# Scoring the tile of both heads with products of 64 rows, two at a time in the array's row groups

## The chip, the cores and the metric

The kernel runs on one core of a Trainium2 chip. The metric is the device time of one execution in microseconds. The engines: PE multiplies (its weight loads, PEld, are shown apart), DVE (vector), ACT (scalar) and POOL work on tiles in SBUF and PSUM, SP issues transfers.

## The reference

Attention over 4 batches of 8 heads, with the queries averaged in twos (576 queries, 1152 keys, head size 64); then a soft mixture of 8 small experts; then a layer with `h - tanh(h)`. Only the attention is touched.

```python
q_pool = q.reshape(B, H, S // 2, 2, D).mean(axis=3)
scores = scale * np.matmul(q_pool, k.transpose(0, 1, 3, 2))
scores = scores - np.max(scores, axis=-1, keepdims=True)
attn = np.exp(scores)
attn = attn / (np.sum(attn, axis=-1, keepdims=True) + 1e-09)
return np.matmul(attn, v).astype(np.float32)
...
x = _moe_ref(x=x, **moe_kwargs)
return _moe2_ref(x=x, **moe2_kwargs)
```

## The kernel before, in words

The 32 heads are worked in 16 pairs. A pair's keys and queries are transposed on PE and then split, each value into a high part in the short format (fp32r) and the low rest. `kT[:, h, :]` holds for head h its high part on one half of the 128 partitions and its low part on the other: the high part of head 0 on rows 0 to 63, that of head 1 on rows 64 to 127 (`HALF`). `qT_hi` and `qT_lo` hold the high and low parts of the queries on both halves. One product of 128 rows so gives q times (k high + k low), and two products, one with `qT_hi` and one with `qT_lo`, give the score.

Each head has 576 queries: four tiles of 128 and a rest of 64. The two rests make one tile, `MIX`, the fifth of nine. Its first 64 columns of the stationary are head 0 and the other 64 head 1; the columns of the other head are zero. It takes four products in each chunk of keys instead of two (both heads `a`, high and low). The chunks are of 512, 512 and 128 keys, each in its PSUM bank (c = 0, 1, 2).

A pair has twelve steps, written out in `SEQ`: nine tiles (T), the queries' transposes of the next pair (Q), those of the keys (K), and an empty one (E). In a step PE does, in this order: the transposes of the probabilities of the tile two steps back, chunks 0 and 1 (`prob_chunk`); the scores of this step's tile, chunks 0 and 1 (`fill(0)`, `fill(1)`); the transposes of chunk 2 of the tile two steps back, for which it waits until DVE has copied chunk 1 out (`second_evac`); the scores of chunk 2; and a piece of the product with V (`pv`). `MIX` is step 5, K is step 6.

DVE does in a step, in this order: the large copy of the transposed probabilities (chunk 1, L454, then `second_evac`), two minima over the 512 columns of banks 0 and 1 (L537; each waits for its count of `scores_full`), the small copy of chunk 2 (L454), and the last minimum (L542), which gives ACT the bias of the exponential (L590). PE signals `scores_full` once for each chunk.

Of the kernel before, what the change touches and what calls it, by code (L numbers as in the profile page):

```python
# [10 lines left out]
P = 128  # L11
# [6 lines left out]
def attention(nc, dram, sizes, sb, x, ident, rep, rep_ready, rep_step, early, prefetch):  # L18
# [5 lines left out]
    QT = SQ // P  # L24
    QR = SQ - QT * P
    TILES = 2 * QT + 1
    CHUNK = [(0, 4), (4, 8), (8, 9)]
# [5 lines left out]
    MIX = (None, QT)  # L33
# [23 lines left out]
    with ExitStack() as ctx:  # L57
        def sem(name):
            return ctx.enter_context(nc.semaphore(name))
# [31 lines left out]
        zeroed, ident_ready = sem("zeroed"), sem("ident_ready")  # L91
        k_copied, k_high, k_low, q_sum = sem("k_copied"), sem("k_high"), sem("k_low"), sem("q_sum")
        first_kh, first_kl, first_qh, first_ql = sem("first_kh"), sem("first_kl"), sem("first_qh"), sem("first_ql")
        part_done = sem("part_done")
        scores_full, neg_done, exp_done = sem("scores_full"), sem("neg_done"), sem("exp_done")
        ktr_full, qtr_full, q_evac, q_high, q_low = (
            sem("ktr_full"), sem("qtr_full"), sem("q_evac"), sem("q_high"), sem("q_low"))
# [107 lines left out]
        HALF = (slice(0, D), slice(D, P))  # L205
# [63 lines left out]
        def slot_banks(s):  # L269
            return ps[:, 3 * (s % 2):3 * (s % 2) + 3, :]  # L270
# [39 lines left out]
        @block.tensor  # L310
        def _(pe):
            def transposes(kind, n, banks, c):

                if kind == "K":
                    if c == 0:
                        pe.wait_ge(k_in, n * 32 + 32)
                    for m in range(*CHUNK[c]):
                        at = (m - CHUNK[c][0]) * P
                        last = nc.tensor.transpose(banks[:, c, at:at + P], k_nat[:, m].rearrange("p h d -> p (h d)"), ident[:])
                    if c == 2:  # L320
                        last.then_inc(ktr_full, 1)
                elif c == 0:
                    pe.wait_ge(q_sum, n * 2 + 2)
                    for t in range(QT):
                        nc.tensor.transpose(banks[:, 1, t * P:(t + 1) * P], q_both[:, t].rearrange("p h d -> p (h d)"), ident[:])
                elif c == 1:
                    nc.tensor.transpose(banks[:, 0, BANK - P:BANK], q_both_r[:].rearrange("p h d -> p (h d)"), ident[:])
                else:
                    nc.tensor.transpose(banks[:, 2, 0:P], q_both_r[:].rearrange("p h d -> p (h d)"), ident[:]).then_inc(qtr_full, 1)

            def scores(par, j, banks, c):

                h, t = TILE[j]
                if h is None:
                    parts = [(qT[par][:, QT * P + QR * a:QT * P + QR * a + P], a) for qT in (qT_hi, qT_lo) for a in range(2)]
                else:
                    col = h * B_TILES + t * P
                    parts = [(qT[par][:, col:col + P], h) for qT in (qT_hi, qT_lo)]
                k0, k1 = CHUNK[c][0] * P, CHUNK[c][1] * P
                for n, (stationary, a) in enumerate(parts):  # L340
                    last = nc.tensor.matmul(banks[:, c, 0:k1 - k0], stationary, kT[par][:, a, k0:k1],  # L341
                                            start=(n == 0), stop=(n == len(parts) - 1))
                last.then_inc(scores_full, 1)

            def prob_chunk(p, par, j, s, c, out_before):

                tau = p * TILES + j
                if c == 0:
                    wait(pe, exp_done, tau + 1)
                    wait(pe, first_evac, tau)  # L350
                    if out_before is not None:
                        wait(pe, out_evac, out_before)
                elif c == 2:
                    wait(pe, second_evac, tau + 1)
                src = prob[prob_index(par, j)]
                for kt in range(*CHUNK[c]):
                    last = nc.tensor.transpose(block_at(s, kt), src[:, kt * P:(kt + 1) * P], ident[:])  # L357
                last.then_inc(ptr_full, 1)

            def pv(p, par, g, lo, hi):  # L360
                if lo == hi:
                    return
                n = GN[g]
                if lo == 0:
                    pe.wait_ge(v_in[par], (p // 2) * 16 + 16)
                    wait(pe, pv_evac, p * 2 + g)

                    tiles = p * TILES + (G0 if g == 0 else TILES)
                    wait(pe, first_evac, tiles)
                    wait(pe, second_evac, tiles)  # L370
                    wait(pe, third_evac, tiles)
                for m in range(lo, hi):
                    kt, h = PV_ORDER[m]
                    last = nc.tensor.matmul(ps[64 * h:64 * h + D, VBANK, 0:n], v_nat[par][:, h, kt, :], probT[g][:, kt, h, :],  # L374
                                            start=(kt == 0), stop=(kt == KT - 1))
                if hi == len(PV_ORDER):
                    last.then_inc(pv_done, 1)

            def out_chunk(p, g, tiles_before):
                pe.wait_ge(pv_evac, p * 2 + g + 1)  # L380
                wait(pe, first_evac, tiles_before)
                wait(pe, out_evac, p * 2 + g)
                for n in range(2):
                    last = nc.tensor.transpose(ps[:, TBANK, n * P:(n + 1) * P], outT[g][:, n * P:(n + 1) * P], ident[:])
                if GN[g] > 2 * P:
                    last = nc.tensor.transpose(ps[0:QR, TBANK, 2 * P:3 * P], outT[g][:, 2 * P:2 * P + QR], ident[:])
                last.then_inc(otr_full, 1)

            pe.wait_ge(zeroed, 4)
            pe.wait_ge(ident_ready, 1)  # L390
            for kind, s in (("K", -2), ("Q", -1)):
                for c in range(NCH):
                    transposes(kind, 0, slot_banks(s), c)

            def body(p, par, first, last):
                for s in steps_of(last):
                    t2 = job_at(s, 2, first, last)
                    tile2 = t2 if t2 and t2[0] == "T" else None
                    job = job_at(s, 0, first, last)
                    if job and job[0] == "E":  # L400
                        job = None

                    def fill(c):
                        if job[0] == "T":
                            scores(par, job[1], slot_banks(s), c)
                        else:
                            transposes(job[0], p + 1, slot_banks(s), c)

                    if tile2:
                        _, j, back = tile2  # L410
                        out_before = None
                        for g in range(2):
                            for b in range(3):
                                so = OUT_STEP[g] - STEPS * b
                                if s - 3 <= so < s:
                                    out_before = (p - b) * 2 + g + 1
                        for c in (0, 1):
                            prob_chunk(p - back, par ^ back, j, s, c, out_before)
                    for g in range(2):
                        for b in (0, 1):  # L420
                            if OUT_STEP[g] == s + STEPS * b and not (b and first):
                                done = [k for k in range(s + 1) if job_at(k, 2, first, last) and job_at(k, 2, first, last)[0] == "T"]
                                jj = job_at(done[-1], 2, first, last)
                                out_chunk(p - b, g, (p - jj[2]) * TILES + jj[1] + 1)
                    if job:
                        slot_free(pe, p, s, first, last)
                        if job == ("T", 0, 0):
                            if first:
                                pe.wait_ge(first_kl, 2)
                                pe.wait_ge(first_ql, 4)  # L430
                                pe.wait_ge(zeroed, 8)
                            wait(pe, k_low, p * 2)
                            wait(pe, q_low, p * 4)
                        fill(0)
                        fill(1)
                    if tile2:
                        prob_chunk(p - back, par ^ back, j, s, 2, None)
                    if job:
                        fill(2)
                    for g, b, (lo, hi) in groups_at(s, PV_STEPS, first, last):  # L440
                        pv(p - b, par ^ b, g, lo, hi)
            over_pairs(pe, body)
# [897 lines left out]
```

## Time and profile before

| | us |
|---|---|
| median of 3 runs | 929.97 (928.39 to 932.89) |
| the profiled execution | 928.98 |
| its span | 927.1 |
| PE busy | 859.4 (93%) |
| DVE busy | 559.1 (60%) |
| ACT busy | 474.4 (51%) |
| POOL busy | 432.7 (47%) |

The span is what lies between the first and the last instruction of the profiled execution; the time holds about 2 us more around it. A product is busy from its start to its modelled end, and products overlap in the array, so the share of PE is no measure of how densely it is fed: the steps from one start to the next are.

### The profile page before, as it was taken

What the parts mean: (1) busy time and instruction counts of PE and PEld (TensorE: products, weight loads), DVE (VectorE), ACT (ScalarE), POOL (GpSimd) and SP (SyncE); (2) the same over time, 40 slices, a digit from 0 to 9 for tenths busy, and PEclk for the clock granted to TensorE, in tenths of its full rate; (3) what the DMA queues carried; (4) which work ended last, traced back from release to release, by engine and by line L of the source; (5) the groups of instructions that cost most, each with busy time, mean ns of one, the idle gap of its engine ahead of it and who ended that gap; (6) DMA issues with size and microseconds to landing.
All of it is one profiled execution on the core that took longest, in us unless ns stands there. A gap on an engine that the chain in (4) does not pass through costs nothing. (4 is left out here: it accounts for less than half of the span.)

```text
span 927.1 us, 16086 instructions
## 1 busy us (share of the span) xinstructions
PE 859.4 (93%) x5499; PEld 622.0 (67%) x5499; DVE 559.1 (60%) x1165; ACT 474.4 (51%) x683; POOL 432.7 (47%) x277
## 2 busy tenths in 40 slices
PE   4899999999999999999999999878769999999998
PEld 3676776776666767766766766544225888888886
DVE  4676676676676666766666766350007666666763
ACT  3555455555555555555554554321009666666662
POOL 2845746746647548448448440000008644333343
PEclk9999999999999999999999999989879999999999
DMA  5443303303203113023033043408991000000000
GB/s 133 158 107 81 81 2 80 73 6 79 52 27 79 31 48 79 14 65 79 0 79 79 1 164 136 182 1 321 398 402 59 24 24 23 23 23 23 23 16 29
DMA packets 84208, 76.53 MB, mean 83 GB/s; under 512 B 42448, under 2 KB 62928, under 8 KB 83664
## 3 DMA queue, kind: packets, MB, share of 16 engines
q1 hardware_dynamic: 84176, 76.11, 26.0%
q8 instruction: 20, 0.33, 0.1%
q14 instruction: 12, 0.10, 0.0%
HBM read 71.37 MB, written 4.72 MB: 82 GB/s over the span
## 5 line engine op out<-in xcount | busy, mean ns | idle before, releaser
L590 ACT ACTIVATE prob<-ps,neg_max 128x1152 f32<-128x1152 f32 x144 | 175.4, 1218 | 75.7 <-DVE spare L542 75.7
L357 PE MATMUL ps<-ident,prob 128*128 128x128 f32 x1296 | 201.6, 283 | 10.6 <-ACT prob L590 7.8
L537 DVE TENSOR_REDUCE part_neg<-ps 128x1 f32<-128x512 f32 x288 | 186.2, 683 | 27.1 <-PE ps L341 26.7
L357 PEld LDWEIGHTS ps<-ident,prob 128*128 128x128 f32 x1296 | 143.3, 140 | 83.2 <-issue 36.6
L454 DVE COPY probT<-ps 128x512 f32<-128x512 f32 (+1 forms) x256 | 124.4, 486 | 120.1 <-PE ps L357 108.8
L341 PE MATMUL ps<-kT,qT_hi 128*128 128x512 f32 (+1 forms) x480 | 176.4, 385 | 6.1 <-DVE qT_lo L477 6.1
L601 ACT ACTIVATE probT<-ps 128x512 f32<-128x512 f32 x144 | 86.2, 599 | 158.3 <-PE ps L357 156.5
L374 PE MATMUL ps<-probT,v_nat 128*64 128x256 f32 (+1 forms) x1152 | 163.7, 415 | 1.1 <-DVE probT L452 1.0
L341 PE MATMUL ps<-kT,qT_lo 128*128 128x512 f32 (+1 forms) x480 | 159.7, 356 | 0.0
L217 POOL TENSOR_TENSOR qT_hi<-q_raw,ones 64x576 fp32r<-64x576 f32 x60 | 68.6, 1143 | 171.0 <-PE ps L341 144.2
L341 PEld LDWEIGHTS ps<-kT,qT_hi 128*128 128x128 f32 x480 | 94.3, 202 | 22.4 <-issue 12.2
L374 PEld LDWEIGHTS ps<-probT,v_nat 128*64 128x64 f32 x1152 | 73.7, 136 | 48.9 <-issue 8.7
L1057 PE MATMUL ps<-w_hi,g_even 128*128 128x512 f32 x320 | 102.6, 392 | 2.2 <-POOL g_even L1141 2.0
L341 PEld LDWEIGHTS ps<-kT,qT_lo 128*128 128x128 f32 x480 | 90.7, 192 | 10.1
L223 POOL TENSOR_TENSOR qT_lo<-q_raw,qT_hi 64x576 fp32r<-64x576 f32 x60 | 84.6, 1411 | 4.7
L1057 PE MATMUL ps<-w_hi,g_odd 128*128 128x512 f32 x256 | 81.7, 390 | 0.0
L235 POOL TENSOR_TENSOR kT<-k_raw,kT 64x1152 fp32r<-64x1152 f32 x30 | 79.4, 2646 | 2.3
L1141 POOL TENSOR_TENSOR g_even<-slot,g_even 128x1024 fp32r<-128x1024 f32 x20 | 48.2, 2411 | 58.0 <-ACT g_even L1102 58.0
L231 POOL TENSOR_TENSOR kT<-k_raw,ones 64x1152 fp32r<-64x1152 f32 x30 | 63.1, 2104 | 20.3 <-ACT k_raw L555 19.1
L1057 PEld LDWEIGHTS ps<-w_hi,g_even 128*128 128x128 f32 x320 | 60.1, 188 | 15.7 <-POOL g_even L1141 3.1
L1115 ACT ACTIVATE slot<-ps 128x1024 f32<-128x1024 f32 x36 | 37.0, 1029 | 64.6 <-PE ps L1041 64.6
L1180 DVE SCALAR_TENSOR_TENSOR slot<-slot,ps 128x1024 f32<-128x1024 f32 x36 | 44.0, 1222 | 38.6 <-ACT ps L1117 38.5
(140 smaller groups left out, 1050.6 us busy)
## 6 DMA issues: line engine op xcount, KB each, us to landing
slot<-in_moe_w SPq DMA_DIRECT2D x16, 2048.0 KB, 13.4
k_nat<-in_k SPq DMA_DIRECT2D x32, 288.0 KB, 4.2
v_nat<-in_v SPq DMA_DIRECT2D x16, 576.0 KB, 4.7
q_nat<-in_q SPq DMA_DIRECT2D x32, 256.0 KB, 4.3
out<-res SPq DMA_DIRECT2D x18, 256.0 KB, 2.0
slot<-in_moe_w_in SPq DMA_DIRECT2D x2, 2048.0 KB, 21.5
slot<-in_moe_w_out SPq DMA_DIRECT2D x8, 512.0 KB, 17.1
q_nat_r<-in_q SPq DMA_DIRECT2D x32, 64.0 KB, 3.8
```

The source lines that it names most:

```text
L217: pool.tensor_tensor(qT_hi[par][half, at], q_raw[HALF[h], Q_FROM[h]:Q_FROM[h] + SQ], ones[HALF[h], :].broadcast_to([D, SQ]), ALU.mult).the ...
L223: pool.tensor_tensor(qT_lo[par][half, at], q_raw[HALF[h], Q_FROM[h]:Q_FROM[h] + SQ], qT_hi[par][HALF[h], at].bitcast(F32), ALU.subtract).t ...
L231: pool.tensor_tensor(kT[par][HALF[h], h, :], k_raw[HALF[h], :], ones[HALF[h], :].broadcast_to([D, S]), ALU.mult).then_inc(k_high, 1)
L235: pool.tensor_tensor(kT[par][HALF[1 - h], h, :], k_raw[HALF[h], :], kT[par][HALF[h], h, :].bitcast(F32), ALU.subtract).then_inc(k_low, 1)
L341: last = nc.tensor.matmul(banks[:, c, 0:k1 - k0], stationary, kT[par][:, a, k0:k1], start=(n == 0), stop=(n == len(parts) - 1))
L357: last = nc.tensor.transpose(block_at(s, kt), src[:, kt * P:(kt + 1) * P], ident[:])
L374: last = nc.tensor.matmul(ps[64 * h:64 * h + D, VBANK, 0:n], v_nat[par][:, h, kt, :], probT[g][:, kt, h, :], start=(kt == 0), stop=(kt == ...
L454: return eng_copy(probT[g][:, k0:k1, h, col:col + P], src.rearrange("p (c q) -> p c q", c=n))
L537: nc.vector.tensor_reduce(part[:, c:c + 1], slot_banks(s)[:, c, :], AX.X, ALU.min).then_inc(part_done, 1)
L590: nc.scalar.activation(prob[prob_index(par, n)][:], slot_row(s), ACT.Exp, bias=neg_max[:, n:n + 1], scale=-1.0, accum_out=sums).then_inc(e ...
L601: evac_chunk(lambda d, s_: nc.scalar.activation(d, s_, ACT.Copy), s, j, 0).then_inc(first_evac, 1)
L1057: last = nc.tensor.matmul(ps[:, 2 * HB + i, :], a[par][:, ft * CW + i * P:ft * CW + (i + 1) * P], w(ft), start=(ft == 0 and k == 0), stop= ...
```

## The change

In the tile `MIX` chunks 0 and 1 are no longer filled one after the other. First come the four high products of 128 rows. Then the low part of q meets only k's high part: four products of 64 rows, on rows 0 to 63 for head 0 and on rows 64 to 127 for head 1, in two pairs. In a pair the two heads write two different banks, and in the second pair they have changed banks. Between the pairs PE waits for a new semaphore, `mix_low`, that the last product of the first pair counts. The product of q low and k low is left out in these two chunks. `scores_full` is raised by 2 behind the last product, where it was raised by 1 behind each chunk. Chunk 2 is as before.

```diff
-        part_done = sem("part_done")
+        part_done, mix_low = sem("part_done"), sem("mix_low")
...
+            def mix_scores(p, par, banks):
+
+                def stationary(qT, a):
+                    return qT[par][:, QT * P + QR * a:QT * P + QR * a + P]
+
+                def keys(a, c):
+                    return kT[par][:, a, CHUNK[c][0] * P:CHUNK[c][1] * P]
+
+                for c in range(2):
+                    for a in range(2):
+                        nc.tensor.matmul(banks[:, c, :], stationary(qT_hi, a), keys(a, c), start=(a == 0), stop=False)
+                for n in range(2):
+                    if n == 1:
+                        pe.wait_ge(mix_low, p + 1)
+                    for a in range(2):
+                        c = a ^ n
+                        last = nc.tensor.matmul(banks[:, c, :], stationary(qT_lo, a)[HALF[a], :], keys(a, c)[HALF[a], :], start=False, stop=(n == 1))
+                    if n == 0:
+                        last.then_inc(mix_low, 1)
+                last.then_inc(scores_full, 2)
...
-                        fill(0)
-                        fill(1)
+                        if job[0] == "T" and TILE[job[1]] == MIX:
+                            mix_scores(p, par, slot_banks(s))
+                        else:
+                            fill(0)
+                            fill(1)
```

In PE's queue of the kernel before, this is step 5 of a pair and the start of step 6; `ps` is PSUM, `prob` the probabilities, and the words in brackets are the semaphores that a row waits for.

```order
L341 MATMUL ps<-kT_72,qT_hi_74 128x512 [waits exp_done]
L341 MATMUL ps<-kT_72,qT_hi_74 128x512
L341 MATMUL ps<-kT_72,qT_lo_76 128x512 x2
L341 MATMUL ps<-kT_72,qT_hi_74 128x512 x2
L341 MATMUL ps<-kT_72,qT_lo_76 128x512 x2
L357 MATMUL ps<-ident,prob_79 128x128 [waits second_evac]
L341 MATMUL ps<-kT_72,qT_hi_74 128x128 x2
L341 MATMUL ps<-kT_72,qT_lo_76 128x128 x2
L357 MATMUL ps<-ident,prob_80 128x128 [waits first_evac,exp_done]
L357 MATMUL ps<-ident,prob_80 128x128 x7
L319 MATMUL ps<-ident,k_nat 128x128 [waits k_in,exp_done]
```

The same place in the changed kernel (the lines behind the new function have moved by 21 or more, so L357 is now L378):

```order
L355 MATMUL ps<-kT_72,qT_hi_74 128x512 [waits exp_done]
L355 MATMUL ps<-kT_72,qT_hi_74 128x512 x3
L361 MATMUL ps<-kT_72,qT_lo_76 128x512 x2
L361 MATMUL ps<-kT_72,qT_lo_76 128x512 [waits mix_low]
L361 MATMUL ps<-kT_72,qT_lo_76 128x512
L378 MATMUL ps<-ident,prob_79 128x128 [waits second_evac]
L341 MATMUL ps<-kT_72,qT_hi_74 128x128 x2
L341 MATMUL ps<-kT_72,qT_lo_76 128x128 x2
L378 MATMUL ps<-ident,prob_80 128x128 [waits first_evac,exp_done]
L378 MATMUL ps<-ident,prob_80 128x128 x7
L319 MATMUL ps<-ident,k_nat 128x128 [waits k_in,exp_done]
```

The eight products stay eight; the four high ones stand together, the four low ones behind them, and a wait stands before the third low one. Those of L361 have 64 rows.

DVE's queue at this place has the same rows in the same order in both kernels; this is that of the kernel before, from the large copy of step 5 to that of step 6.

```order
L454 COPY probT_81<-ps 128x4x128 [waits ptr_full]
L537 TENSOR_REDUCE part_neg<-ps 128x1 [waits scores_full,neg_done]
L537 TENSOR_REDUCE part_neg<-ps 128x1 [waits scores_full]
L454 COPY probT_81<-ps 128x128 [waits scores_full,ptr_full]
L542 TENSOR_SCALAR spare,neg_max<-ps,part_neg 128x128 [waits part_done,scores_full]
L454 COPY probT_81<-ps 128x4x128 [waits ptr_full]
```

No row moved: what changes is that both rows of L537 now find their count of `scores_full` reached by one signal.

## Rows read from the trace of the kernel before

**Rows 1.** The page: busy us, share of the span, instructions.

```profile
PE 859.4 (93%) x5499; PEld 622.0 (67%) x5499; DVE 559.1 (60%) x1165; ACT 474.4 (51%) x683; POOL 432.7 (47%) x277
```

**Rows 2.** Windows, 38 to 607 us: length, then busy us of each engine, clock, DMA.

```profile
38.00:607.00 569.00, 546.55 (x3748) 389.42 (x3749) 370.71 (x922) 295.21 (x483) 310.49 (x201) 1.00 0.25 72
```

**Rows 3.** Timeline, the mixed tile in pair 8: start us, us, engine, line, operands [idle before].

```profile
313.53 0.71 PE L341 MATMUL ps<-kT,qT_hi 128*128 128x512 f32 x2
...
314.08 0.62 PE L341 MATMUL ps<-kT,qT_lo 128*128 128x512 f32 x2
...
314.54 0.63 PE L341 MATMUL ps<-kT,qT_hi 128*128 128x512 f32 x2
...
314.74 0.69 DVE L537 TENSOR_REDUCE part_neg<-ps 128x1 f32<-128x512 f32 x1
...
315.00 0.62 PE L341 MATMUL ps<-kT,qT_lo 128*128 128x512 f32 x2
...
315.46 0.27 PE L357 MATMUL ps<-ident,prob 128*128 128x128 f32 x1
...
315.67 0.69 DVE L537 TENSOR_REDUCE part_neg<-ps 128x1 f32<-128x512 f32 x1 [0.23 <-PE ps L341]
...
316.27 0.28 DVE L454 COPY probT<-ps 128x128 f32<-128x128 f32 x1
...
316.50 0.41 DVE L542 TENSOR_SCALAR_CACHE_REDUCE spare<-ps,part_neg 128x128 f32<-128x128 f32 x1
...
316.87 1.04 PE L319 MATMUL ps<-ident,k_nat 128*128 128x128 f32 x8
...
317.07 0.69 DVE L454 COPY probT<-ps 128x512 f32<-128x512 f32 x1 [0.15 <-PE ps L357]
...
317.13 1.21 ACT L590 ACTIVATE prob<-ps,neg_max 128x1152 f32<-128x1152 f32 x1
...
317.82 0.33 PE L357 MATMUL ps<-ident,prob 128*128 128x128 f32 x1
...
317.98 0.27 PE L319 MATMUL ps<-ident,k_nat 128*128 128x128 f32 x1
...
318.19 1.08 PE L374 MATMUL ps<-probT,v_nat 128*64 128x256 f32 x8
...
318.23 0.20 ACT L590 ACTIVATION_READ_ACCUMULATOR prob<-ps,neg_max 128x1 f32 x1
...
319.20 1.09 PE L357 MATMUL ps<-ident,prob 128*128 128x128 f32 x8
```

**Rows 4.** Timeline of PE, the first two products of an ordinary tile.

```profile
302.42 0.48 PE L341 MATMUL ps<-kT,qT_hi 128*128 128x512 f32 x1
302.73 0.39 PE L341 MATMUL ps<-kT,qT_lo 128*128 128x512 f32 x1
```

**Rows 5.** Timeline, the first PV products; and line L374: ns min/median/max.

```profile
318.18 0.20 PEld L374 LDWEIGHTS ps<-probT,v_nat 128*64 128x64 f32 x4 [0.17 <-issue]
318.19 0.44 PE L374 MATMUL ps<-probT,v_nat 128*64 128x256 f32 x2
...
L374 PE MATMUL ps<-probT,v_nat x8: 379/379/430, 318.2 to 318.9; 128*64 128x256 f32 x8
```

**Rows 6.** Timeline of DVE, the large copy of step 6 in pairs 0 and 14.

```profile
33.53 0.69 DVE L454 COPY probT<-ps 128x512 f32<-128x512 f32 x1 [0.17 <-PE ps L357]
...
530.64 0.69 DVE L454 COPY probT<-ps 128x512 f32<-128x512 f32 x1 [0.19 <-PE ps L357]
```

**Rows 7.** Timelines of POOL and PE, pair 8: the last split, the next pair's first product.

```profile
325.96 5.37 POOL L235 TENSOR_TENSOR kT<-k_raw,kT 64x1152 fp32r<-64x1152 f32 x2
...
334.43 0.48 PE L341 MATMUL ps<-kT,qT_hi 128*128 128x512 f32 x1
```

**Rows 8.** The chain that ended last, one piece; and a window of 10 us.

```profile
647.61 16.74 DMA slot<-in_moe_w
...
660.00:670.00 10.00, 5.97 (x50) 2.02 (x46) 0.19 (x1) 0.38 (x1) 0.00 (x0) 0.66 1.04 398
```

## The prediction

> **What bounds the kernel now.** I read the page's busy shares first, then one long window over the middle of attention, then the timeline of the slot in which the tile of both heads is scored, then the same slot in the other pairs, and last the chain and the clock in the expert layers.
>
> The page says PE is busy for 93% of the span [rows 1], and in the stretch from 38 to 607 us, where nearly all sixteen pairs lie, PE is busy 546.55 of 569.00 us and DVE 370.71 [rows 2]. The first reading is that PE bounds attention, and that any matmul saved is time saved. That is too coarse here. What counts is who comes last at PE's waits just behind the changed block, and the timeline of one pair shows it [rows 3].
>
> Call M the start of the block, 313.53. Eight products of 512 columns fill it, and the next PE instruction, the transpose of L357, starts at 315.46, M+1.93. The products follow at 0.23 us each (314.08 to 314.54 is two of them, 0.46), and one product lasts 0.39 to 0.40 us from start to end; the first behind a change of operand kind lasts 0.48 and is followed after 0.31 [rows 4]. So the four high products start at M, +0.31, +0.54 and +0.78.
>
> DVE then reduces the two banks. The first reduction starts at M+1.21 as soon as DVE is free, while PE is still on the second bank. The second starts at M+2.14 (315.67), 0.05 behind the end of the last product (315.00+0.62 = 315.62): it waits for PE. Behind it in DVE's queue stand, back to back: the small probT copy at 316.27 (0.60 after the second reduction), the min of L542 at 316.50, and the large probT copy at 317.07, which had waited 0.15 for PE, so DVE was free at 316.92. That last copy ends at 317.76, and PE's transpose of L357 starts at 317.82, 0.06 later: PE's K transposes before it (L319) start at 316.87, seven steps of 0.11 and one more put the next instruction at 317.75. So in this slot DVE, not PE, comes last, with 0.15 us of room. It is so in all sixteen pairs: the room is 0.15 or 0.16 in pairs 2 to 13 and 0.17 to 0.19 in pairs 0, 1, 14 and 15 (two of these four are shown) [rows 6].
>
> **The change, part by part.** Outside this block the order is the same on every engine.
>
> 1. PE's own work. Four low products of 128 rows become four of 64 rows, each pair in two row groups and two banks. If a pair runs at once, PE streams six lengths of 0.23 instead of eight: 0.46 us less per pair, 7.4 us in 16.
>
> 2. The change of tiling. Nothing before uses row groups, but PV uses column tiles of 64 columns, and the change into them can be read: the last K transpose starts at 317.98, lasts 0.27, and the first PV product starts at 318.19 [rows 3], 0.21 later where transposes otherwise follow at 0.11 (the eight at 316.87 take 1.04, less 0.27, over seven steps). That is 0.10 us more; put differently, the next starts only 0.06 before the end of the one before, where products of one kind start 0.17 before it. I take 0.10 for the row mode, in and out; its ends are 0 and the full separation in step 5. The Trainium skill says in "TensorEngine Tiling (Array Packing)", Key Properties, that a change of tiling mode drains TensorE; it has no figure, and the column case here agrees with 0.10.
>
> 3. Whether a pair runs at once. The two first PV products, in two column groups, both lie within one row of 0.44 us with 0.43 for a single one, so they start within 0.01 [rows 5]. I take the same for row groups. The first of a mode or behind a wait pays its weight load: 0.48 instead of 0.40 for 128 columns [rows 4]; I take 0.50 for each pair.
>
> 4. The new wait. Pair two may not start until pair one has ended, since each bank gets both. PE waits for its own last product. Behind it in PE's queue stand the second pair, the small transpose of L357, the scores of chunk 2 and the transposes of step 6; DVE's two reductions wait for the second pair, and ACT's exponential for DVE. The latency of a release is 0.05 to 0.06 (the reduction 0.05 behind the product, PE 0.06 behind the copy [rows 3]).
>
> The block then reads: fourth high product ends at M+1.18, pair one starts at +1.12, ends at +1.62, pair two starts at +1.67, ends at +2.17, and the next PE instruction starts at about +2.10 against +1.93. So PE's own path is already 0.17 longer, 2.7 us in 16: the wait and two changes of mode eat more than the two products saved.
>
> 5. The release of DVE, which is what decides. The first bank's signal is now given with the second's, behind the very last product. The first reduction can start at M+2.17+0.05 = +2.22 instead of +1.21, the second follows after 0.60, the small copy after another 0.60: M+3.42 instead of M+2.74. That is 0.68 us later on DVE; min and large copy follow as before, so the large copy starts 0.68-0.15 = 0.53 later, and with it PE's transpose at 317.82. PE's own delay of 0.17 is hidden under that.
>
> Does it hold behind this point? What follows in the next slots waits for PE (the PV block, L357 at 319.20), so it shifts whole. The exponential of this tile (317.13, and its sum at 318.23 for 0.20) ends at 318.43; 0.68 later is 319.11, and PE wants it at 319.20+0.53, so no second wait. Pool's splitting ends at 331.33, and the next pair's first product, which needs it, starts at 334.43 [rows 7]: 3 us of room, and its start moves along. Nothing between pairs gives time back, since PE is released by its own followers. In the expert layers the chain goes over weight transfers that are issued behind attention's end, such as the one at 647.61 of 16.74 us [rows 8]; they shift too.
>
> Sum: 16 × 0.53 = 8.5 us. The profiled execution took 928.98 (span 927.1); with 8.5 it is 937.5. The median of the runs is 929.97, 0.99 above it, which gives 938.5.
>
> **Bounds of the unknown terms.** Cheap end: mode change 0 (pair one at +1.01), no weight load shown (0.40), release 0.05: pair one ends at +1.41, pair two at +1.86, reduction at +1.91, small copy at +3.11: 0.37-0.15 = 0.22 a pair, 3.5 us. Even with no wait at all (last product starts at +1.24, ends at +1.64, small copy at +2.89) the delay is 0.15, just the room: zero. Because DVE comes last, the saved products cannot show. Dear end: the row groups do not overlap. Each pair then takes 0.23 more, which puts 0.46 on the 0.53: 0.99 × 16 = 15.8 us. If the four even ran apart at 0.50 each (last end +3.17) it would be 1.53 × 16 = 24.5 us. I take 0.53, nearest to the column-tile rows.
>
> **Rivals.**
> - Faster. PE's queue is the bound and DVE's delay is taken up, because the reductions turn out shorter than their spacing or PE's transpose does not need the late copy at that point. It would have to hold in the slot of L357 at 317.82. With the cheap end's block the next PE instruction starts at 1.86-0.17 = +1.69, 0.24 earlier: 3.8 us in 16, 926.2. With the products alone, no wait and no change of mode, 7.4 us, 922.6. It decides only where that copy is not awaited, and the last product ends before M+2.00, so that PE goes on before +1.93. For it speaks only the 93% of PE; against it the 0.06 between copy and transpose in the rows. The Trainium skill, "TensorEngine Tiling (Array Packing)", Theoretical Speedup and When to Use Tiling, gives up to a factor of 2 for contractions of 64 or less; applied to the low products alone that is these 7.4 us, and the trace's order behind the block speaks against it.
> - No change. The cheap end: 0 to 0.29 a pair, that is up to 4.6 us, about 933.5. For it: no row shows the row mode, and its change may cost less than the column mode's.
> - The change doesn't do what it says: the two row groups run one after the other, 15.8 us, 945.8; at worst 24.5, 954.5. For it: rows of fp32r products on 64 rows are nowhere in the trace. Against: the column pairs run at once.
>
> **How the numbers follow.** About 0.5% or 4.7 us is what a measurement of this kernel tells from none. The forecast (3.5 to 12 us, with 0.02 of its chance below 4.7) gets 0.64, the cheap case 0.11, the serial case 0.15, the worst 0.05, the faster one 0.05. Slower by over 0.5%: 0.62+0.15+0.05 = 0.82; within: 0.11+0.02 = 0.13; faster: 0.05. The forecast's own range is 933.5 to 942; the range reaches from 933 (leaving the faster case and most of the small ones) to 948 (serial case and 2 us for the clock, which stands at 0.66 in a stretch of the expert layers [rows 8] and whose dips may fall otherwise when all is shifted).
>
> **What would show it.** In the profile after: the mixed block's transposes start at M+2.1 or so; the first reduction of that tile is released by PE at about M+2.2, with the second right behind it; PE's transpose of the third chunk in the next slot starts about 0.5 later, behind DVE's copy; the distance of this block from that of the next pair grows by 0.5; a pair of low products starts within 0.02 us. Wrong would be: no PE wait for DVE in that slot, low products spaced at 0.23 inside a pair, or a gain in PE's step that reaches the next pair.

## The result

| | median us | runs |
|---|---|---|
| before | 929.50 | 8 |
| changed | 935.46 (934.78 to 936.57) | 8 |

The ratio of the changed kernel to the kernel before is 1.006, 95% interval 1.0042 to 1.0078: slower by 6.0 us, where 8.5 were forecast. The profiled execution took 935.52 with a span of 933.6, 6.5 more than before [rows 1].

The page of the changed kernel, busy us, share and instructions by engine:

```profile
PE 863.6 (93%) x5499; PEld 615.3 (66%) x5499; DVE 556.3 (60%) x1165; ACT 475.9 (51%) x683; POOL 432.2 (46%) x277
```

PE's busy time grew by 4.2 us although 32 product lengths of 0.23 were to be saved: the shares say nothing of the cause. The timeline of the changed block does. It answers row for row to [rows 3]; M is now 317.19. Columns: start us, us, engine, line, operands, and the idle time before the row.

```profile
317.19 1.17 PE L355 MATMUL ps<-kT,qT_hi 128*128 128x512 f32 x4
...
318.29 1.06 PE L361 MATMUL ps<-kT,qT_lo 64*128 64x512 f32 x4
318.85 0.19 PEld L361 LDWEIGHTS ps<-kT,qT_lo 64*128 64x128 f32 x2 [0.38 <-PE ps L361]
...
319.29 0.33 PE L378 MATMUL ps<-ident,prob 128*128 128x128 f32 x1
...
319.40 1.29 DVE L561 TENSOR_REDUCE part_neg<-ps 128x1 f32<-128x512 f32 x2 [1.02 <-PE ps L361]
...
320.60 0.28 DVE L478 COPY probT<-ps 128x128 f32<-128x128 f32 x1
...
320.75 1.04 PE L319 MATMUL ps<-ident,k_nat 128*128 128x128 f32 x8
320.83 0.41 DVE L566 TENSOR_SCALAR_CACHE_REDUCE spare<-ps,part_neg 128x128 f32<-128x128 f32 x1
321.16 0.08 DVE L566 DVE_READ_ACCUMULATOR spare<-ps,part_neg 128x1 f32 x1
321.16 0.69 DVE L478 COPY probT<-ps 128x512 f32<-128x512 f32 x1
...
321.90 0.33 PE L378 MATMUL ps<-ident,prob 128*128 128x128 f32 x1
...
322.27 1.08 PE L395 MATMUL ps<-probT,v_nat 128*64 128x256 f32 x8
...
323.29 1.09 PE L378 MATMUL ps<-ident,prob 128*128 128x128 f32 x8
```

PE goes on at M+2.10 (319.29), the reductions start at +2.21 (319.40), back to back, after 1.02 us in which DVE waited for PE. The small copy starts at +3.41 (320.60), the large one at +3.97 (321.16), and PE's small transpose at +4.71 (321.90) instead of +4.29. PE had been ready for it earlier: the eight K transposes start at 320.75, so that the next could follow at 321.63; it waits 0.27, where the kernel before waited 0.07 (317.82 instead of 317.75 [rows 3]). From there on all is shifted by 0.42 to 0.43: the V products start at +5.08 instead of +4.66, L378 at +6.10 instead of +5.67.

Do the two products of a pair run at once? A narrow window on the first pair, and then the durations (ns, min/median/max) of line L361:

```profile
318.29 0.50 PE L361 MATMUL ps<-kT,qT_lo 64*128 64x512 f32 x2
```

```profile
L361 PE MATMUL ps<-kT,qT_lo x12: 492/498/502, 318.3 to 390.9; 64*128 64x512 f32 x12
```

Two products of 0.50 lie within 0.50: they start together.

The waits between 103 and 530 us, "who <- for whom: us, times, longest". First the changed kernel, in two pieces, then the kernel before:

```profile
PEld ps L378 <- DVE probT L478: 22.4, 72, 0.4
...
DVE part_neg L561 <- PE ps L361: 12.2, 12, 1.0
...
PEld ps L361 <- PE ps L361: 4.1, 11, 0.4
```

```profile
DVE part_neg L561 <- PE ps L341: 15.2, 11, 1.4
```

```profile
DVE part_neg L537 <- PE ps L341: 19.4, 24, 1.5
PEld ps L357 <- DVE probT L454: 18.2, 60, 0.4
```

DVE's wait for scores rose from 19.4 to 27.4 us (15.2 and 12.2), 0.67 more in each of the twelve pairs; at the mixed tile it waits 1.02 in one piece, where it waited 0.23 for the second bank alone [rows 3]. PE's wait for DVE's large copy rose from 18.2 us in 60 waits to 22.4 in 72: twelve new waits, one in each pair. In e3 below, which changes nothing but the step of the K transposes, they are gone (18.1 us, 60 times). And PE waits 0.4 a pair for itself.

The best measure of the change is the distance from pair to pair. The last K transpose stands once in each pair; these are its rows in pairs 2 and 14 (twelve distances), before and changed:

```profile
104.38 0.27 PE L319 MATMUL ps<-ident,k_nat 128*128 128x128 f32 x1
...
531.55 0.27 PE L319 MATMUL ps<-ident,k_nat 128*128 128x128 f32 x1
```

```profile
105.94 0.27 PE L319 MATMUL ps<-ident,k_nat 128*128 128x128 f32 x1
...
538.22 0.27 PE L319 MATMUL ps<-ident,k_nat 128*128 128x128 f32 x1
```

(531.55-104.38)/12 = 35.60 us before, (538.22-105.94)/12 = 36.02 changed: 0.43 a pair, 6.8 us in 16. In these two kernels the twelve distances differ among themselves by at most 0.14 and alternate with the parity of the pair; the mean over twelve evens that out. The spans of the two profiled executions differ by 6.5, the medians by 6.0. The distance is what the experiments are read by; a table of it stands at their end, and the last section says why the medians scatter more.

### The profile page after: what moved, and what is told of

Read it like the earlier page. It is cut to its first block and busy times, and to the rows that moved or that the text cites. A ratio compares the mean times of both kernels' runs of the same rounds, so it can differ in the third digit from the quotient of the medians.

```text
span 933.6 us, 16086 instructions
## 1 busy us (share of the span) xinstructions
PE 863.6 (93%) x5499; PEld 615.3 (66%) x5499; DVE 556.3 (60%) x1165; ACT 475.9 (51%) x683; POOL 432.2 (46%) x277
## 5 line engine op out<-in xcount | busy, mean ns | idle before, releaser
L378 PE MATMUL ps<-ident,prob 128*128 128x128 f32 x1296 | 202.6, 284 | 12.7 <-ACT prob L614 7.8
L378 PEld LDWEIGHTS ps<-ident,prob 128*128 128x128 f32 x1296 | 143.3, 140 | 90.0 <-issue 40.5
L341 PE MATMUL ps<-kT,qT_hi 128*128 128x512 f32 (+1 forms) x416 | 155.2, 381 | 6.1 <-DVE qT_lo L501 6.1
L341 PE MATMUL ps<-kT,qT_lo 128*128 128x512 f32 (+1 forms) x416 | 139.8, 351 | 0.0
L341 PEld LDWEIGHTS ps<-kT,qT_hi 128*128 128x128 f32 x416 | 84.5, 206 | 19.7 <-issue 12.3
L341 PEld LDWEIGHTS ps<-kT,qT_lo 128*128 128x128 f32 x416 | 78.8, 193 | 7.3
L1081 PEld LDWEIGHTS ps<-w_hi,g_even 128*128 128x128 f32 x320 | 60.2, 188 | 15.8 <-POOL g_even L1165 3.1
```

The source lines that it names most:

```text
L1081: last = nc.tensor.matmul(ps[:, 2 * HB + i, :], a[par][:, ft * CW + i * P:ft * CW + (i + 1) * P], w(ft), start=(ft == 0 and k == 0), stop= ...
```

## The experiments

Theory: behind the block DVE comes last, so the late signal of the first bank costs more than PE's own longer path, and the one hides the other. Rival: the loss is PE's own, the wait for itself and the changes of mode.

**Late signal alone** (e1). Products as before the change; only the signal is late.

```diff
-                last.then_inc(scores_full, 1)
+                if h is not None or c == 2:
+                    last.then_inc(scores_full, 1)
+                elif c == 1:
+                    last.then_inc(scores_full, 2)
```

> The kernel before, its products untouched (128 rows, order as before), but in the mixed tile the signal for the first score bank is given together with that of the second, behind the last product. Release theory (DVE comes last behind the block, and its first reduction now starts a micros. later): last product ends at M+2.09, the two reductions follow from +2.14 back to back, the large probT copy of the next step starts at about +3.90 instead of +3.54, PE's small transpose behind it 0.35 later than before: 0.35 x 16 = 5.6 us slower than before, nearly all that the change lost. Rival (the loss is PE's own: the wait and the changes of mode): PE's block is unchanged, so no difference to before.

Measured 936.91 us median, ratio 1.0073 (1.0044 to 1.0101); 35.95 us a pair, 0.35 over before. Its block starts at 316.42 (M), and behind it the timeline reads:

```profile
316.42 0.48 PE L341 MATMUL ps<-kT,qT_hi 128*128 128x512 f32 x1
...
318.35 0.27 PE L360 MATMUL ps<-ident,prob 128*128 128x128 f32 x1
...
318.55 1.29 DVE L540 TENSOR_REDUCE part_neg<-ps 128x1 f32<-128x512 f32 x2 [0.94 <-PE ps L341]
...
320.32 0.69 DVE L457 COPY probT<-ps 128x512 f32<-128x512 f32 x1
...
321.06 0.33 PE L360 MATMUL ps<-ident,prob 128*128 128x128 f32 x1 [0.27 <-DVE probT L457]
```

PE goes on as early as before (M+1.93), but it stands idle for 0.27 us before the small transpose at 321.06, waiting for the copy of 320.32. A signal alone, with no work added, costs 0.35. In the changed kernel the reductions start another 0.08 later (M+2.21, here +2.13), since PE's block is longer there: 0.35 and 0.08 are the 0.43. The rival's forecast (no difference) falls.

**The V product in front** (e3 and e4). In the step of the K transposes PE does its piece of the V product before the small transpose that waits for DVE, in the changed kernel and in the one before.

```diff
+                    early_pv = SEQ[s % STEPS][0] == "K" and s < STEPS
+                    if early_pv:
+                        for g, b, (lo, hi) in groups_at(s, PV_STEPS, first, last):
+                            pv(p - b, par ^ b, g, lo, hi)
                     if tile2:
                         prob_chunk(p - back, par ^ back, j, s, 2, None)
                     if job:
                         fill(2)
-                    for g, b, (lo, hi) in groups_at(s, PV_STEPS, first, last):
-                        pv(p - b, par ^ b, g, lo, hi)
+                    if not early_pv:
+                        for g, b, (lo, hi) in groups_at(s, PV_STEPS, first, last):
+                            pv(p - b, par ^ b, g, lo, hi)
```

> The changed kernel, with the piece of the V product in the step of the K transposes put ahead of the small transpose that waits for DVE's large copy, instead of behind it. Release theory: PE has about 1 us of other work while DVE is late, so only PE's own path stays longer (0.22 a pair in the changed trace, less the 0.07 that PE waited before): 2.4 to 3.5 us slower than before, 3 us faster than the changed kernel. Rival: the wait isn't what costs, no difference to the changed kernel (6 us over before).

> The kernel before with the same move of the V product. PE waited 0.07 us a pair for DVE there: at most 1.1 us faster than before, which these rounds can hardly tell from nothing; in the trace the distance from pair to pair shrinks by 0.05 to 0.08 us. If DVE had not been last in the kernel before, no change of that distance.

Measured on the changed kernel: 934.47 us, ratio 1.0032 (1.0011 to 1.0052), 35.68 a pair. By the distance that is 1.3 us over before, by the median 4.9; the last section comes back to that. On the kernel before: 926.90 us, ratio 0.998 (0.9963 to 0.9996), 35.47 a pair. Their timelines, first on the changed kernel:

```profile
318.66 0.69 DVE L483 COPY probT<-ps 128x512 f32<-128x512 f32 x1
...
319.21 1.08 PE L395 MATMUL ps<-probT,v_nat 128*64 128x256 f32 x8
...
320.23 0.33 PE L378 MATMUL ps<-ident,prob 128*128 128x128 f32 x1
```

and on the kernel before:

```profile
316.21 0.69 DVE L459 COPY probT<-ps 128x512 f32<-128x512 f32 x1 [0.16 <-PE ps L357]
...
316.98 1.08 PE L374 MATMUL ps<-probT,v_nat 128*64 128x256 f32 x8
...
317.99 0.33 PE L357 MATMUL ps<-ident,prob 128*128 128x128 f32 x1
...
318.27 1.04 PE L357 MATMUL ps<-ident,prob 128*128 128x128 f32 x8
```

In both the copy is done before PE asks for it: it ends at 319.35, under the V products, and at 316.90, just before them, and the transpose comes at 320.23 and 317.99, when PE is through with them. The move takes 0.34 from the changed kernel and 0.12 from the one before. The difference, 0.22, is the part of the loss that goes when PE has no wait for DVE there; what is left, 35.68-35.47 = 0.21, is PE's own path. The move gained more than expected on both (0.12 where 0.05 to 0.08 were). 0.07 of it is the wait. The other 0.05 appears behind it, where the eight transposes of the next step no longer follow the V products: in the kernel with the move they last 1.04 (the row of 318.27) against 1.09 before [rows 3].

The kernel before with this move is 0.2% faster than without it, at the edge of what its rounds tell (0.04 to 0.37%).

**Low products first** (e2), with the signals one by one.

```diff
-                for c in range(2):
-                    for a in range(2):
-                        nc.tensor.matmul(banks[:, c, :], stationary(qT_hi, a), keys(a, c), start=(a == 0), stop=False)
                 for n in range(2):
...
-                        last = nc.tensor.matmul(banks[:, c, :], stationary(qT_lo, a)[HALF[a], :], keys(a, c)[HALF[a], :], start=False, stop=(n == 1))
+                        last = nc.tensor.matmul(banks[:, c, :], stationary(qT_lo, a)[HALF[a], :], keys(a, c)[HALF[a], :], start=(n == 0), stop=False)
                     if n == 0:
                         last.then_inc(mix_low, 1)
-                last.then_inc(scores_full, 2)
+                for c in range(2):
+                    for a in range(2):
+                        last = nc.tensor.matmul(banks[:, c, :], stationary(qT_hi, a), keys(a, c), start=False, stop=(a == 1))
+                    last.then_inc(scores_full, 1)
```

> The changed kernel with the low products (64 rows, in pairs, the wait between them) put ahead of the four high ones, and the two banks signalled one by one as before the change. PE's work, wait and changes of mode stay. Release theory: PE goes on at M+2.00 (before 1.93, changed 2.10), the first bank is signalled at about +1.7, the second reduction starts at about +2.36, DVE's large copy is hardly later than PE's own shift: 0.07 to 0.12 a pair, 1 to 2 us slower than before, 4 to 5 us faster than the changed kernel. Rival (wait and modes on PE): as slow as the changed kernel, about 6 us over before.

Measured 934.75 us, ratio 1.0059 (1.0036 to 1.0081), 35.88 a pair: 0.29 over before, where 0.07 to 0.12 was expected. By the median, 5.2 us over before, this is nearer to the rival's 6 than to my 1 to 2. Its timeline:

```profile
315.25 1.06 PE L378 MATMUL ps<-ident,prob 128*128 128x128 f32 x8
...
316.24 1.07 PE L358 MATMUL ps<-kT,qT_lo 64*128 64x512 f32 x4
...
318.02 1.29 DVE L561 TENSOR_REDUCE part_neg<-ps 128x1 f32<-128x512 f32 x2 [0.76 <-PE ps L363]
...
319.90 0.69 DVE L478 COPY probT<-ps 128x512 f32<-128x512 f32 x1
...
320.65 0.33 PE L378 MATMUL ps<-ident,prob 128*128 128x128 f32 x1
```

DVE does what was expected: first reduction at 318.02, M+1.78 (M is 316.24), and PE's small transpose at 320.65, M+4.41, 0.12 behind the kernel before. What I had left out stands ahead of M. From the eight transposes at 315.25 to the first product it is 0.99 here, where it is 0.82 in the kernel before and in the changed one, in which a product of 128 rows comes there. The change of mode costs 0.17 behind transposes, against 0.09 behind the high products (318.29 where 317.19+0.78+0.23 = 318.20 was due). 0.17+0.12 is the 0.29 measured.

**Low first with the V product in front** (e5), the edits of e2 and e3 together, asks whether that loss is PE's own.

> The low products first, banks signalled one by one, and the V product of the K step put ahead of the small transpose. The low-first kernel lost 0.29 us a pair against the kernel before (35.885 to 35.60). If that is PE's own path (0.17 for the change of mode in front of the block, 0.13 in the block), the V product in front cannot hide it: 0.30 over the kernel before with the same move (35.47), so 35.77 a pair, 2.7 us slower than before. Rival (DVE is still what is late there): the move hides it, 35.5 to 35.6.

Measured 936.21 us, ratio 1.0067 (1.0042 to 1.0092); 35.75 a pair, 0.27 over the kernel before with the same move. It is PE's own. The median is 6.3 us over before, where 0.15 a pair makes 2.4; see the clock in the last section.

**Both products of a pair in the same rows** (e6). The wait between the pairs stays.

```diff
-                    for a in range(2):
-                        c = a ^ n
-                        last = nc.tensor.matmul(banks[:, c, :], stationary(qT_lo, a)[HALF[a], :], keys(a, c)[HALF[a], :], start=False, stop=(n == 1))
+                    for c in range(2):
+                        last = nc.tensor.matmul(banks[:, c, :], stationary(qT_lo, n)[HALF[n], :], keys(n, c)[HALF[n], :], start=False, stop=(n == 1))
```

> The changed kernel, but each pair of low products has both products in the same row group (head 0 in both banks, then head 1 in both), so that they cannot run at once; the wait between the pairs stays. If the pairs of the changed kernel do overlap: each pair is longer by one product, 0.23, together 0.46: 36.02+0.46 = 36.48 us a pair, 14 us slower than before. Rival (they don't overlap): as the changed kernel, 36.02.

Measured 945.24 us, ratio 1.0164 (1.0123 to 1.0205); 36.46 a pair, 0.44 over the changed kernel. Timeline of PE:

```profile
322.26 1.52 PE L360 MATMUL ps<-kT,qT_lo 64*128 64x512 f32 x4
```

The four low products span 1.52 us, in the changed kernel 1.06: 0.23 for each of the two pairs. The row groups do overlap fully in the changed kernel, and the change does what it says.

**The wait already met** (e7): first pair, the four high products, second pair; V product in front.

```diff
-                for c in range(2):
-                    for a in range(2):
-                        nc.tensor.matmul(banks[:, c, :], stationary(qT_hi, a), keys(a, c), start=(a == 0), stop=False)
                 for n in range(2):
                     if n == 1:
                         pe.wait_ge(mix_low, p + 1)
                     for a in range(2):
                         c = a ^ n
-                        last = nc.tensor.matmul(banks[:, c, :], stationary(qT_lo, a)[HALF[a], :], keys(a, c)[HALF[a], :], start=False, stop=(n == 1))
+                        last = nc.tensor.matmul(banks[:, c, :], stationary(qT_lo, a)[HALF[a], :], keys(a, c)[HALF[a], :], start=(n == 0), stop=(n == 1))
                     if n == 0:
                         last.then_inc(mix_low, 1)
+                        for c in range(2):
+                            for a in range(2):
+                                nc.tensor.matmul(banks[:, c, :], stationary(qT_hi, a), keys(a, c), start=False, stop=False)
```

> Based on the changed kernel with the V product in front: the first low pair, then the four high products, then the second low pair, so that the wait is long met when it is reached, and PE changes mode three times instead of once inside and at the front of the block. PE's own path: 0.17 for the change in front, first high product at +0.44, second pair at +1.56, on at +2.00: 0.24 to 0.29 over the kernel before with the same move (35.47), so 35.71 to 35.76 a pair, no better than with the wait (35.68): about 2 us slower than before. Rival (the wait is the dear part, the changes of mode cheap): 35.5 or less.

Measured 935.53 us, ratio 1.0056 (1.004 to 1.0073); 35.76 a pair, 0.29 over the kernel before with the same move, 0.08 over the changed kernel with it.

```profile
314.38 1.06 PE L378 MATMUL ps<-ident,prob 128*128 128x128 f32 x8
315.37 0.50 PE L358 MATMUL ps<-kT,qT_lo 64*128 64x512 f32 x2
315.80 1.21 PE L363 MATMUL ps<-kT,qT_hi 128*128 128x512 f32 x4
316.95 0.49 PE L358 MATMUL ps<-kT,qT_lo 64*128 64x512 f32 x2
317.37 0.33 PE L378 MATMUL ps<-ident,prob 128*128 128x128 f32 x1
```

The wait has gone from PE's path (the second pair follows the high products at once), but PE changes between the modes four times in this block, into and out of each pair, instead of twice, and from the transposes at 314.38 to the first pair it is 0.99 again. That eats what the wait gave.

**The wait without row groups** (e8): four high and four low products of 128 rows, the wait in the middle of the low ones; V product in front.

```diff
-                for n in range(2):
-                    if n == 1:
+                for c in range(2):
+                    if c == 1:
                         pe.wait_ge(mix_low, p + 1)
                     for a in range(2):
-                        c = a ^ n
-                        last = nc.tensor.matmul(banks[:, c, :], stationary(qT_lo, a)[HALF[a], :], keys(a, c)[HALF[a], :], start=False, stop=(n == 1))
-                    if n == 0:
+                        last = nc.tensor.matmul(banks[:, c, :], stationary(qT_lo, a), keys(a, c), start=False, stop=(a == 1))
+                    if c == 0:
                         last.then_inc(mix_low, 1)
```

> Four high and four low products of 128 rows, with PE's wait for its own product between the second and the third low one, both banks signalled at the end, V product in front. No row groups at all. PE's own path: the third low product follows the second after 0.56 instead of 0.23, so 0.33 over the kernel before with the same move (35.47): 35.80 a pair, 3.2 us slower than before. Rival (the latency is covered by queued work): 35.47.

Measured 933.18 us, ratio 1.0035 (1.0021 to 1.0049); 35.80 a pair, 0.32 over the kernel before with the same move.

```profile
315.48 1.17 PE L355 MATMUL ps<-kT,qT_hi 128*128 128x512 f32 x4
316.49 1.42 PE L360 MATMUL ps<-kT,qT_lo 128*128 128x512 f32 x4
317.75 0.27 PE L377 MATMUL ps<-ident,prob 128*128 128x128 f32 x1
```

The block goes from 315.48 to 317.75, 2.27 where 1.93 is the length without a wait. So one wait of PE for its own last product is worth 0.32 to 0.34 us here.

All distances, as (row of pair 14 less row of pair 2)/12; the columns say which kernel's signals and PE order it has:

| kernel | a pair, us | over before | over before with V in front |
|---|---|---|---|
| before | 35.60 | 0 | |
| changed | 36.02 | 0.43 | |
| late signal alone (e1) | 35.95 | 0.35 | |
| low first (e2) | 35.88 | 0.29 | |
| same rows (e6) | 36.46 | 0.86 | |
| before, V in front (e4) | 35.47 | -0.12 | 0 |
| changed, V in front (e3) | 35.68 | 0.08 | 0.21 |
| low first, V in front (e5) | 35.75 | 0.15 | 0.27 |
| wait already met, V in front (e7) | 35.76 | 0.16 | 0.29 |
| wait without row groups, V in front (e8) | 35.80 | 0.20 | 0.32 |

## Why the prediction was right, and by how much it missed

The direction and the mechanism held, the size was 8.5 where 6.0 us were measured (6.8 by the distances). By its own steps:

- Step 1 and 3, the saving and the overlap: right. The trace shows the pairs start together, and taking the overlap away costs 0.44 a pair, two products of 0.23 in all (e6).
- Step 2, the change of mode at 0.10: right inside the block (0.09), though 0.17 behind transposes, which this change doesn't meet and e2 and e7 do.
- Step 4, the wait: pair two at +1.67 was worked out, +1.66 is measured; PE goes on at +2.10, as worked out. The wait alone costs 0.33 (e8). PE's own path was put at 0.17 longer; it is 0.21. The K transposes start 0.22 later in their block than before (M+3.56 against +3.34), 0.05 of it from the first transpose behind the row mode, which lasts 0.33 instead of 0.27. With the saving of 0.46 and the wait at 0.33, 0.34 is left for the way into the row groups and out. The rows give the pieces: 0.09 in; 0.20 out, since the transpose starts 0.43 behind the second pair (318.85 to 319.29) where products of one kind follow at 0.23; and the 0.05 of that transpose, which the prediction had at nothing. How much of the way out is the change of mode and how much a weight load wasn't separated.
- Step 5, the release of DVE, which the prediction said decides: the reductions at +2.22 and the small copy at +3.42 were worked out, +2.21 and +3.41 are measured. That it decides was shown from both sides: the late signal alone costs 0.35 (e1), and with work put in front of the wait only PE's own 0.21 remains (e3 against e4).
- The term that was mis-sized is the room on DVE. I took 0.15 a pair from the idle time of the large copy [rows 3]. That time is counted from the end of the row before it, which is DVE's read of its accumulator. In the changed kernel, where nothing holds the copy up, it starts with that read, both at 321.16, and 0.33 behind the min's start; before it was 0.57 behind it (316.50 to 317.07). The room was 0.24. The kernel before shows it too, one step earlier, where nothing holds the copy up:

```profile
313.70 0.41 DVE L542 TENSOR_SCALAR_CACHE_REDUCE spare<-ps,part_neg 128x128 f32<-128x128 f32 x1
...
314.04 0.08 DVE L542 DVE_READ_ACCUMULATOR spare<-ps,part_neg 128x1 f32 x1
314.04 0.69 DVE L454 COPY probT<-ps 128x512 f32<-128x512 f32 x1
...
316.83 0.09 DVE L542 DVE_READ_ACCUMULATOR spare<-ps,part_neg 128x1 f32 x1
```

The copy of 314.04 starts with the read, 0.34 behind the min's start; the read of 316.83 ends at 316.92, from where the 0.15 was counted. With the room of 0.24 the step reads 0.68-0.24 = 0.44, and the trace shows 0.42 at PE's transpose. Over 16 pairs that is 7.0 instead of 8.5 us.
- The rival that the groups don't overlap (15.8 us) is out by e6, and came out there at the size given (0.46 a pair more was expected, 0.44 measured). The faster rival, with PE's queue as the bound, is out by e1. The rival of no change (0 to 0.29 a pair) put the change of mode and the weight load at nothing, and is out by the distance, 0.43: the rows show 0.09 for the way in and 0.50 for a low product.

The two losses don't add. The late signal by itself costs 0.35 and PE's own path by itself 0.21, together 0.43: the path over DVE is the later one at the small transpose and sets the time, and PE's longer block shows only in the 0.08 by which it makes that path later.

A second low pair without any order behind the first wasn't tried, since both would write one bank.

## What to carry to other kernels

Before products are packed into row groups, count what the packing adds on PE's path: two products saved here were 0.46 us, and the wait for PE's own last product (0.33) and the way into the row groups and out (about 0.34) were more. Then see when the consumers' signals come: putting the low products of two banks behind the high ones of both delays the first signal by a microsecond and DVE's later work by 0.67, and 0.24 us of room don't take that up. Read the room of a waiting instruction from two starts in a place where it doesn't wait, not from the idle time that the row shows.

## What was not expected of the hardware

The change into row groups cost 0.09 us behind products of 128 rows and 0.17 behind fp32 transposes. The Trainium skill says in "TensorEngine Tiling (Array Packing)", Key Properties, that changing the tiling mode drains TensorE. The traces agree in that a change costs time, 0.09 and 0.17; why it costs more behind the transposes wasn't tested.

The stretch behind attention is less steady than the change under study. From the last K transpose of pair 14 to the end of the span it is 395.5 us in the kernel before (927.1-531.55) and 395.4 in the changed one, but 396.7 in e2 and 400.4 in e1, with the same work there. The mean granted clock of 590 to 720 us (the third figure from the end) is 0.89 in the kernel before and 0.84 in e1:

```profile
590.00:720.00 130.00, 102.55 (x844) 56.04 (x841) 37.44 (x65) 38.94 (x54) 21.61 (x11) 0.89 0.59 226
```

```profile
590.00:720.00 130.00, 102.27 (x835) 55.33 (x836) 31.85 (x64) 30.43 (x47) 13.96 (x8) 0.84 0.63 242
```

The clock stands at 1.2 instead of 2.4 GHz for part of that stretch. In the kernel before, PE is busy for 1.34 us of the 5 from 660 to 665, and behind that the granted clock is 0.50:

```profile
660.00:665.00 5.00, 1.34 (x16) 0.37 (x12) 0.00 (x0) 0.00 (x0) 0.00 (x0) 0.82 1.04 395
665.00:670.00 5.00, 4.62 (x42) 1.65 (x38) 0.19 (x1) 0.38 (x1) 0.00 (x0) 0.50 1.05 401
```

Where these parts fall differs from run to run, and the time of one kernel goes with them; which of the two is the cause wasn't tested. In the rounds of e1 to e4 the kernel before took 929.2 us (median of 19 executions) with a mean granted clock of 0.985 or more over the whole execution, and 933.0 (seven) with 0.979 to 0.983. Among the executions at 0.985 or more alone e1 is 5.7 us slower than before, e2 4.5 and e3 1.1, and e4 is 2.6 faster; sixteen distances give 5.6, 4.6, 1.3 and 2.0. Eight of the twelve executions of e3 and all of e5 and e7 had less than 0.985, and their medians look slower than their pairs are.
